# A token's products with itself and its predecessor, taken by matmuls as a level of their own

### What does this kernel compute?

```python
for t in range(S):
    cur = np.einsum('bhd,bhe->bhde', u[None] * kt, vt)
    y[:, :, t] = np.einsum('bhd,bhde->bhe', rt, state + cur)
    state = wt[:, :, :, None] * state + np.einsum('bhd,bhe->bhde', kt, vt)
# x = y by token
rms = np.sqrt(np.mean(x * x, axis=-1, keepdims=True) + 1e-06)
g = (x / rms * rms_g) @ w_gate
x = (g / (1 + np.exp(-g)) * ((x / rms * rms_g) @ w_val)) @ w_out
x = ((x @ w_a) * (x @ w_b)) @ w_out2
```

### What was edited?

The products with the token itself and the predecessor come from TensorE. A new first level takes k of the even token with r of the odd one (`pairs_and_own`), before any scaling, and the full 32 x 32 squares of u k with r, of which the diagonal is kept. u k is made by ScalarE (`with_bonus`) from k by feature. GpSimd's products, VectorE's sums, and the loads of r and k by token go. VectorE places two parts of level 0's products by mask, and the updates of r at level 0 come behind that level's matmuls, where they were done ahead. All attention slots but the levels move two later. r_flat and the squares get space of their own.

```diff
-LEVEL_END = LEVEL_AT + 2 * (NL - 1)
-R_FLAT_AT = (11, 12)
-DIAG_AT = (10, 12)
-ATTEND_AT = (14, 16)
-STATE_AT = 23
-FIRST_STATE = 30
-MEAN_AT, MS_AT, NEWTON_AT, NORM_AT = 21, 22, 24, 26
-SPLIT_AT = 27
-UPDATE_AT = (30, 31)
-FIRST_UPDATE_AT = (19, 20)
+LEVEL_END = LEVEL_AT + 2 * NL
+R_FLAT_AT = (13, 14)
+DIAG_AT = (12, 14)
+ATTEND_AT = (16, 18)
+STATE_AT = 25
+FIRST_STATE = 32
+MEAN_AT, MS_AT, NEWTON_AT, NORM_AT = 23, 24, 26, 28
+SPLIT_AT = 29
+BONUS_AT = 33
...
-            def load_by_token(q):
+            def load_v(q):
                 if q:
                     sp.wait_ge(y_done, chunk_n(q - 1, B - 1))
-                    sp.wait_ge(sq_summed, chunk_n(q - 1, B - 1))
-                for a in range(2):
-                    sp.dma_start(place["rs"][a:P:2], r_s[q]).then_inc(tok_in, 16)
-                sp.dma_start(ks, k_s[q]).then_inc(tok_in, 16)
-                if q:
                     sp.wait_ge(u_done, chunk_n(q - 1, B - 1))
                 sp.dma_start(vv, v_s[q]).then_inc(v_in, 16)
...
                 if li == 0:
                     pool.wait_ge(w_in, 16 * (q + 1))
-                    pool.wait_ge(k_in, 16 * (q + 1))
-                else:
-                    pool.wait_ge(lev_done, level_n(q, li, c))
+                pool.wait_ge(lev_done, level_n(q, li, c))
                 e = even_cols(kk[:, c * PAIRS:(c + 1) * PAIRS, :], L)
                 nc.gpsimd.tensor_tensor(e, e, totals(L, c, 1, slice(0, ROWS)), ALU.mult)\
                   .then_inc(k_upd, 1)
 
-            def near_product(q, c, first):
-
-                if not first:
-                    nc.gpsimd.tensor_tensor(rs[:, c], rs[:, c], uu, ALU.mult).then_inc(near_done, 1)
-                    return
-                if c == 0:
-                    pool.wait_ge(tok_in, 48 * (q + 1))
-                    if q == 0:
-                        pool.wait_ge(u_in, 32)
-                kb = ks[:, c:c + 1, :].broadcast_to([P, 2, DM])
-                link(nc.gpsimd.tensor_tensor(rs[:, c], rs[:, c], kb, ALU.mult))
...
+            def with_bonus(q):
+
+                act.wait_ge(k_in, 16 * (q + 1))
+                if q == 0:
+                    act.wait_ge(u_in, 16)
+                else:
+                    act.wait_ge(lev_done, level_n(q - 1, 0, B - 1))
+                for g in range(PAIRS):
+                    src = kk.rearrange("p (c g) t -> p c g t", c=B)[:, :, g]
+                    last = nc.scalar.activation(ku[:, :, g], src, ACT.Copy, scale=ucol[0:ROWS, g:g + 1])
+                last.then_inc(bonus_done, 1)
...
-            def sum_near(q, c):
-
-                dve.wait_ge(near_done, chunk_n(q, c))
-                nc.vector.reduce_sum(near[:, c].rearrange("p z h -> p (z h)"),
-                                     rs[:, c].rearrange("p z (h d) -> p (z h) d", h=H),
-                                     axis=AX_X).then_inc(near_summed, 1)
...
-            def update_first(q, c):
-                update_r(q, 0, c)
-
             def attention(q, k):
-                if q < NQ - 1:
-                    at(k, UPDATE_AT if q else FIRST_UPDATE_AT, update_first, q + 1)
-                if FAR - 1 <= q < NQ - 1:
-                    at(k, SUM_NEAR_AHEAD, sum_near, q + 1)
-                    at(k, PUT_NEAR_AHEAD, put_near, q + 1)
                 if LEVEL_AT <= k < LEVEL_END:
-                    li, c = 1 + (k - LEVEL_AT) // B, (k - LEVEL_AT) % B
+                    li, c = (k - LEVEL_AT) // B, (k - LEVEL_AT) % B
                     if q or li < NL - 1:
                         dve.wait_ge(lev_done, level_n(q, li, c))
                         update_r(q, li, c)
...
-                        nc.vector.copy_predicated(odd_cols(diag[:, c], L), m, src).then_inc(masked, 1)
-                if q < FAR:
-                    at(k, SUM_NEAR[q], sum_near, q)
-                    at(k, PUT_NEAR[q], put_near, q)
+                        ins = nc.vector.copy_predicated(odd_cols(diag[:, c], L), m, src)
+                        if li == 0:
+                            link(ins)
+                            src = a_ps[c][:, H * T // 2:H * T * 3 // 2].rearrange("p (h t) -> p h t", h=H)
+                            m = same.rearrange("p (o t) -> p o t", o=1).broadcast_to([P, H, T]).bitcast(U32)
+                            ins = nc.vector.copy_predicated(diag[:, c], m, src)
+                        ins.then_inc(masked, 1)
...
-            for c in range(B):
-                update_r(0, 0, c)
-            dve.wait_ge(pool_set, 3)
...
+            def pairs_and_own(q, c):
+
+                if c == 0:
+                    pe.wait_ge(r_in, 32 * (q + 1))
+                    pe.wait_ge(bonus_done, q + 1)
+                if q:
+                    pe.wait_ge(s_upd, chunk_n(q - 1, c))
+                elif c == 0:
+                    pe.wait_ge(zeroed, 3)
+                for p in range(PAIRS):
+                    g = c * PAIRS + p
+                    for s in range(0, C, T):
+                        o = a_ps[c][s:s + T, p * T:(p + 1) * T]
+                        nc.tensor.matmul(o.rearrange("p (h b l) -> p h b l", h=2, l=1),
+                                         kk[:, g, s:s + T], odd_cols(rr[:, g, :, s:s + T], 1),
+                                         start=True, stop=True)
+                for p in range(PAIRS):
+                    g = c * PAIRS + p
+                    for s in range(0, C, T):
+                        o = a_ps[c][s:s + T, H * T // 2 + p * 2 * T:H * T // 2 + (p + 1) * 2 * T]
+                        last = nc.tensor.matmul(o.rearrange("p (h t) -> p h t", h=2),
+                                                ku[:, c, p, s:s + T], rr[:, g, :, s:s + T],
+                                                start=True, stop=True)
+                last.then_inc(lev_done, 1)
```

More of the change, by code:

```diff
@@ L62 @@
 LEVEL_AT = 0
-LEVEL_END = LEVEL_AT + 2 * (NL - 1)
-R_FLAT_AT = (11, 12)
-DIAG_AT = (10, 12)
-ATTEND_AT = (14, 16)
-K_TOKEN_AT = (15, 17)
-SUM_AT = (16, 19)
-STATE_AT = 23
-FIRST_STATE = 30
-MEAN_AT, MS_AT, NEWTON_AT, NORM_AT = 21, 22, 24, 26
-SPLIT_AT = 27
-UPDATE_AT = (30, 31)
-FIRST_UPDATE_AT = (19, 20)
-FAR = 2
-SUM_NEAR, PUT_NEAR = ((9, 10), (8, 9)), ((9, 11), (10, 11))
-SUM_NEAR_AHEAD, PUT_NEAR_AHEAD = (32, 35), (33, 35)
+LEVEL_END = LEVEL_AT + 2 * NL
+R_FLAT_AT = (13, 14)
+DIAG_AT = (12, 14)
+ATTEND_AT = (16, 18)
+K_TOKEN_AT = (17, 19)
+SUM_AT = (18, 21)
+STATE_AT = 25
[3 more added lines that the diff above has]
+BONUS_AT = 33
 WARM_FIRST, WARM_BETWEEN = 12, 14
-CONSTS = C + T + NM * T // 2
+CONSTS = C + T + (NM + 1) * T // 2
 STEP_W = 2 * DM
@@ L126, in constant_columns @@
     s, t = np.arange(C)[:, None], np.arange(T)[None, :]
-    cols = [s == np.arange(C), (s % T == t) | ((t == s % T + 1) & (s % 2 == 0))]
-    for L in LEVELS[1:NM + 1]:
+    cols = [s == np.arange(C), s % T == t]
+    for L in LEVELS[0:NM + 1]:
         odd = [i for i in range(T) if i // L % 2]
@@ L138, in splits_at, with build @@
     return [NSTEPS + n for n in range(NSTEPS) if (NQ - 1) * NJ + free_step(ORDER2[n]) == i]
-def build(nc, r_t, k_t, w_t, r_s, k_s, v_s, u_row, g_col, shape_consts, wts1, wts2, out):
+def build(nc, r_t, k_t, w_t, v_s, u_col, g_col, shape_consts, wts1, wts2, out):
     ctx = ExitStack()
@@ L164, in build @@
         ident = consts[:, 0:C]
-        band = consts[:, C:C + T]
-        masks = consts[:, C + T:].rearrange("p (m t) -> p m t", m=NM)
+        same = consts[:, C:C + T]
+        masks = consts[:, C + T:].rearrange("p (m t) -> p m t", m=NM + 1)
         ones = sb("ones", [P, C])
@@ L169, in build @@
         diag = sb("diag", [P, B, H, T])
-        near = sb("near", [P, B, 2, H])
+        ucol = sb("ucol", [P, PAIRS])
         sizes = dict(k=B * PAIRS * C, w=B * PAIRS * C, r=B * PAIRS * 2 * C, tree=B * PAIRS * C,
-                     a=B * H * C, v=B * DM, rs=B * 2 * DM, ks=B * DM, kt=B * PAIRS * ROWS,
-                     xr=KD * N, y3=N, sum=N, inv=N, st=B * PAIRS * ROWS, u=2 * DM)
+                     a=B * H * C, v=B * DM, rf=B * PAIRS * C, sq=PAIRS * C, ku=B * PAIRS * C,
+                     kt=B * PAIRS * ROWS, xr=KD * N, y3=N, sum=N, inv=N, st=B * PAIRS * ROWS)
         arena = sb("arena", [P, max(sum(sizes.values()), NSTEPS * STEP_W)])
@@ L185, in build @@
         vv = place["v"].rearrange("p (c f) -> p c f", c=B)
-        rs = place["rs"].rearrange("p (c z f) -> p c z f", c=B, z=2)
-        r_flat = place["rs"][0:ROWS, 0:B * PAIRS * C].rearrange("p (g t) -> p g t", t=C)
-        ks = place["ks"].rearrange("p (c f) -> p c f", c=B)
+        r_flat = place["rf"][0:ROWS].rearrange("p (g t) -> p g t", t=C)
+        ku = place["ku"][0:ROWS].rearrange("p (c g t) -> p c g t", c=B, g=PAIRS)
         ktok = place["kt"].rearrange("p (c g d) -> p c g d", c=B, g=PAIRS)
@@ L192, in build @@
         square_sum, inv = place["sum"], place["inv"]
-        squares = place["rs"][0:ROWS, B * PAIRS * C:].rearrange("p (g t) -> p g t", g=PAIRS)
+        squares = place["sq"][0:ROWS].rearrange("p (g t) -> p g t", g=PAIRS)
```

(116 more changed lines are left out.)

### What does the profiler show before the change?

The page is one execution under the profiler, slowest core; times in us unless marked ns, Lnnn a source line. Parts: engine busy times, 40 slices in busy tenths (PEclk is TensorE's granted clock), DMA queues, the critical chain, the costliest instruction groups (busy, mean ns, idle before and its releaser), DMA issues.

```text
span 639.8 us, 15341 instructions
## 1 busy us (share of the span) xinstructions
PE 576.8 (90%) x6368; PEld 552.1 (86%) x6368; DVE 367.6 (57%) x692; ACT 253.6 (40%) x601; POOL 143.0 (22%) x161
## 2 busy tenths in 40 slices
PE   4274889599979989997999999999999999999997
PEld 4253779599968979897889999999999999999997
DVE  5979958995599469938973467523232232323222
ACT  0272287227422832473265455423233232232322
POOL 6634517634054324425330000000000000000000
PEclk8578799899989998999999999999999999999999
DMA  9127118100500141022000550000000000000000
GB/s 275 54 60 248 52 51 225 62 31 4 157 24 10 26 135 31 3 58 102 3 3 8 228 217 1 1 2 23 4 1 26 1 26 0 0 25 0 26 1 25
DMA packets 16573, 35.60 MB, mean 56 GB/s; under 512 B 2048, under 2 KB 9792, under 8 KB 15744
## 3 DMA queue, kind: packets, MB, share of 16 engines
q1 hardware_dynamic: 16240, 34.15, 16.7%
q10 hardware_dynamic: 272, 0.57, 0.3%
HBM read 31.77 MB, written 2.36 MB: 53 GB/s over the span
## 4 chain that ended last, share of the span: by engine, by line
PE 73%; DVE 17%; ACT 5%; issue 3%; DVEq 0%; ACTq 0%
PE o_ps L909 8%; PE g_ps L909 8%; PE v_ps L909 7%; PE o_ps L910 7%; PE o_ps L911 7%; PE g_ps L910 7%; PE g_ps L911 7%; PE v_ps L910 7%; PE v_ps L911 7%; DVE arena L664 5%; PE a_ps L827 2%; DVE arena L761 2%; DVE x_lo L768 1%; DVE w_lo L317 1%; PE y_ps L877 1%
## 5 line engine op out<-in xcount | busy, mean ns | idle before, releaser
L788 DVE TENSOR_TENSOR hid<-v_ps,gated 128x256 f32<-128x256 f32 x144 | 61.1, 424 | 177.2 <-PE v_ps L911 134.0
L617 ACT ACTIVATE h_hi<-hid 128x256 fp32r<-128x256 f32 x144 | 60.2, 418 | 214.3 <-DVE hid L788 214.1
L909 PE MATMUL v_ps<-x_hi,w_hi 128*128 128x256 f32 x432 | 127.4, 295 | 15.2 <-DVE hid L788 15.2
L909 PE MATMUL o_ps<-h_hi,w_hi 128*128 128x256 f32 x432 | 127.3, 295 | 4.6 <-DVE h_lo L793 4.5
L909 PE MATMUL g_ps<-x_hi,w_hi 128*128 128x256 f32 x432 | 127.5, 295 | 2.1 <-ACT gated L608 1.1
L910 PE MATMUL o_ps<-h_lo,w_hi 128*128 128x256 f32 x432 | 123.7, 286 | 0.0
L911 PE MATMUL o_ps<-h_hi,w_lo 128*128 128x256 f32 x432 | 123.6, 286 | 0.0
L910 PE MATMUL g_ps<-x_lo,w_hi 128*128 128x256 f32 x432 | 123.4, 286 | 0.0
L911 PE MATMUL g_ps<-x_hi,w_lo 128*128 128x256 f32 x432 | 123.3, 285 | 0.0
L910 PE MATMUL v_ps<-x_lo,w_hi 128*128 128x256 f32 x432 | 123.0, 285 | 0.0
L911 PE MATMUL v_ps<-x_hi,w_lo 128*128 128x256 f32 x432 | 122.8, 284 | 0.0
(11 more groups left out here) (66 smaller groups left out, 732.0 us busy)
## 6 DMA issues: line engine op xcount, KB each, us to landing
x<-wts SPq DMA_DIRECT2D x18, 384.0 KB, 6.9
arena<-wts SPq DMA_DIRECT2D x6, 1152.0 KB, 12.3
arena<-r_s SPq DMA_DIRECT2D x12, 384.0 KB, 4.1
arena<-w_t SPq DMA_DIRECT2D x6, 448.0 KB, 5.2
arena<-r_t SPq DMA_DIRECT2D x12, 192.0 KB, 4.0
arena<-k_s SPq DMA_DIRECT2D x6, 384.0 KB, 5.3
arena<-v_s SPq DMA_DIRECT2D x6, 384.0 KB, 5.1
arena<-k_t SPq DMA_DIRECT2D x5, 448.0 KB, 3.8
```

The source lines that it names most:

```text
L617: nc.scalar.activation(h_hi[:, i % NH], hid[:, i % 2], ACT.Copy).then_inc(hhi_done, 1)
L788: nc.vector.tensor_tensor(hid[:, i % 2], v_ps[:, 0:N], gated[:, i % 2], ALU.mult)\
L909: nc.tensor.matmul(o, w_hi[w][:, f], hi, start=start, stop=False)
```

### How fast was the old version?

| | |
|---|---|
| median of 3 runs | 642.84 us (641.96 to 647.35) |
| span of the profiled execution | 639.8 us |
| TensorE busy | 576.8 us (90%) |
| VectorE busy | 367.6 us (57%) |
| ScalarE busy | 253.6 us (40%) |
| GpSimd busy | 143.0 us (22%) |
| chain that ended last | TensorE 73%, VectorE 17%, ScalarE 5% |
| mean DMA rate, packets | 56 GB/s, 16573 |

### Did it help?

The edit saved 4.3% of the run time.

The kernel after takes 616.76 us (median of 4 runs, 613.21 to 617.72) beside 643.84 us for the kernel before (now 4 runs, 641.96 to 647.35): 0.957 of it, 95% interval 0.9541 to 0.9599, so 27 us or 4.3% faster.

What follows compares the result with a forecast made beforehand. VectorE was taken to set the pace up to about 54 us, TensorE afterwards, with leftover waits for VectorE. -8.4 - 9 + 6.6 = -10.8 us, from 642.8 to 632 us, range 623 to 640.

Steps and rivals of the forecast that it cites:

- At the start: Attention of block 0, paced by VectorE: long products, sums and placings vanish, level 0 and masked copies come; gives back 8.4 us.
- each held pair of updates: Start: a level's pair of VectorE updates takes 3.39 us beside a GpSimd product, 0.96 without; about 4 x 2.4 us vanish.
- The sums and placings: Start: VectorE's sums and placings of the products by token vanish, 2 x (0.95 + 0.46) = 2.8 us.
- Waits behind the start: Blocks behind the start: half of TensorE's waits for hid (15.2 us) and h_lo (4.1 us) go, 9 us.
- New matmuls on TensorE's path: Five blocks: TensorE gets 64 more matmuls each, 6.6 us, all of it on the bound.
- ScalarE's scalings: Each block: four scalings of some 0.4 us on ScalarE fit its idle time.
- The slower end, 650 us: Level 0's waits, masked copies and GpSimd's remaining updates cancel the gains, matmuls come on top; slower by over 1%: 0.05.

### Why was the prediction wrong?

The direction was right, and so was the mechanism that it rested on, GpSimd's long products holding VectorE up. The size was not: 10.8 us were forecast and 27 came, outside the range of 623 to 640 us. The term that failed is the one for the blocks behind the start, put at 9 us and worth three times that.

**The main cause.** GpSimd's 24 products of 128x768 (1.8 to 2.0 us each) ran beside VectorE operations that read both operands from SBUF, and such an operation did not end before the product beside it had; VectorE's queue is in order, so TensorE waited for what stood behind. With these products alone cut to 16 columns, and all the rest of the old path kept, the kernel before took 605.1 us for 643.5. With products of 600 columns that nobody uses put back into the changed kernel it took 642.0 us for 616.8. With the products kept in the kernel before and the loads, sums and placings almost gone it took 639.4 us for 643.5.

**At the start, -8.4 us forecast, -2.9 measured.** The forecast took each held pair of updates down by 2.4 us, four times (9.6 us, written as 9.8). A round of a level over both chunks took 4.7 us before and 2.6 to 2.9 after, not 2.3, as the updates of k on GpSimd still overlap VectorE's: nine of the first ten pairs of updates took 0.96 to 1.49 us there where 0.85 is undisturbed. From level 1 of the first chunk (12.02 us before, 14.73 after) to level 6 of the second (33.91, 29.95) 6.7 us were won. Level 0, with the first chunk's two masked copies (13.66 to 14.58 us), put the start of level 1 back by 2.7 us, where about 2 for the level and 1.1 for these copies were forecast. The sums and placings, forecast at 2.8 us, were on the chain once and not twice, as the second chunk's ran beside ScalarE's copies of `diag` (35.20 to 37.08 us beside 35.41 to 37.10): from the products of the last level to the first x_lo 16.6 us became 15.8. So the first x_lo (the low half of the first network's input) came 4.8 us earlier, at 45.71 us for 50.51. Of this 2.9 were left at the first gated. TensorE was held by the 14 warming products, which took 5.29 us at a granted clock of 0.62, where they had taken 3.39 us at 1.00; ScalarE was held by the scaling of k for block 1 and a table load ahead of gated. Without the warming products the first gated came 1.6 us earlier, and the kernel took 615.1 us (613.8 to 617.1), not told apart from 616.8. The forecast did not look at what waits beside the chain that was shortened.

**Waits behind the start, -9 us forecast, about -30 by the traces: the step that failed.** The step read TensorE's rows of waits from 66 us on (15.2 us for hid, 4.1 us for h_lo) and took half of them, with no row that says half. Three things were wrong. First, the window began behind the worst place: between the first and the second gated of block 0 lie 13.0 us before and 6.8 after. There two GpSimd products, at 56.14 and 60.00 us, held a weight split (2.72 us, its own time 0.95) and an update of r (3.33 us, held by one of GpSimd's updates of k as well), and TensorE waited 7.25 us for the masked copy behind them (timeline of the kernel before):

```profile
63.13 0.66 PE L827 MATMUL a_ps<-arena 112*32 112x32 f32 x32 [7.25 <-DVE diag L717]
```

Second, nearly all of the waits went, not half: 19.3 us became 1.1. Third, a wait costs more than its length: in blocks 1 and 2 of before the granted clock was 0.97 and 0.94, in the same blocks after it was 1.00. With the products cut short in the kernel before, TensorE's busy time in blocks 1 to 3 fell from 167.1 to 162.6 us for the same matmuls, on top of 11.1 us less idle time. Taken together, the stages behind the start became 21.0 us shorter (10.8 in block 0, 12.4 in blocks 1 to 3, less 2.2 in block 4) although they hold 8.8 us of new matmuls (next point). So what went there was worth 21.0 + 8.8 = 29.8 us, three times the 9 us; with the GpSimd products alone cut short in the kernel before it was 28.3 us. VectorE's own rows would have given a better size. Beside the scaling by inv (12 times, 1351 ns) they show, for the kernel before from 110 to 350 us:

```profile
L768 DVE TENSOR_TENSOR x_lo<-arena,x_hi 128x256 fp32r<-128x256 f32 x12 | 10.8, 902 | 0.9 <-ACT x_hi L581 0.8
...
L754 DVE SCALAR_TENSOR_TENSOR arena<-arena 128x256 f32<-128x256 f32 x4 | 6.2, 1543 | 0.1
...
L753 DVE TENSOR_TENSOR arena<-arena 128x256 f32<-128x256 f32 x4 | 5.1, 1263 | 0.1
```

In the kernel after the same four take 421 to 477 ns, so they were 24 us too long in this window alone. Where TensorE waits for what stands behind them in the same queue, such an excess counts nearly one for one: with the GpSimd products alone cut short, VectorE was busy 5.8 us less in block 1 and 16.1 us less in blocks 1 to 3, and the block was 5.7 us shorter, the three blocks 15.6.

**New matmuls on TensorE's path, +6.6 us forecast, 8.8 by the trace of after.** Chain that ended last, at the head of block 1's step in after (start, us, what):

```profile
119.27 0.39 PE a_ps L729 x31
119.66 0.49 PE a_ps L736 x31
...
121.41 0.39 PE a_ps L729 x31
121.80 0.49 PE a_ps L736 x31
```

0.88 us for each chunk, 1.76 for each of five blocks. The forecast erred twice here, in opposite ways. It took 16 matmuls of each kind for a chunk, as the code has them, but the rows it priced them by count two for each, 32. And the 14 and 27 ns a row were too dear: on the chain it is 0.39/32 = 12 and 0.49/32 = 15 ns, one row of each 32 being missing from it. That all of it lies on the bound was right: block 4, where TensorE had been idle for 0.5 us only, grew by 2.2 us, and with each of these matmuls made twice the kernel after took 632.7 us for 616.8.

**ScalarE's scalings, said to fit its idle time.** True in blocks 1 to 4 (TensorE never idles in blocks 1 to 3), not at the first step, where 1.69 us of them stand ahead of gated.

**The slower end, 650 us**, needed GpSimd's remaining updates to hold VectorE as much as the products did. They do hold it a little (1.42 us for the first pair of updates in after, 0.85 undisturbed), but they are 0.6 to 1.0 us long, and TensorE had no wait at all in blocks 1 to 3.

### What carries over to other kernels?

When an operation on VectorE takes several times what others of its shape take, look at what GpSimd does in the same microseconds, and count its length as VectorE's time: here 37.5 us less of GpSimd's products were 38.0 us less of VectorE's busy time. Size the gain of removing it by the excess of all held operations in the stages where another engine waits for that queue, from the first step on, and not by a share of the waits of the bound engine in a chosen window. For the path that is shortened, look for what else ends near its end (a warm-up, a table load, work moved to an engine thought idle).

### What did the runs show of the hardware?

A GpSimd operation with operands in SBUF held VectorE's by the whole operation and not by a share of its rate. A VectorE operation of 0.42 us beside a GpSimd product of 1.83 us took 2.10 us, and beside one of 1.29 us it took 1.29 us. The Trainium skill says in "GPSIMD Engine Reference", section "8. Key points", that GpSimd shares its SBUF interfaces with VectorE, with contention for VectorE instructions in a 2-port mode or with two SBUF inputs. By that rule, the trace agrees: the held ones (1.91 to 2.10 us) read two operands from SBUF, while hid, which reads one from PSUM and one from SBUF, took its 0.42 us at 179.51 us in the midst of a GpSimd product of 2.01 us.

The second surprise is what doubling the new level's matmuls cost beyond the matmuls: the kernel took 15.9 us more, where they account for 1.76 us in each of five blocks and 1.25 us for each of the two chunks at the start (10.65 to 11.90 us for the first), 11.3 us in all. Three rows of TensorE's waits, 7.1 us together, name nothing that it waited for. The cause stays open.
